# The own-token value product of a recurrent attention moves from GpSimd to ScalarE

## The diff under test

GpSimd's product of values and diagonals is left out of its loop. ScalarE makes the same tile in eight copies, one for each head, each scaled by that head's column of the diagonals; they stand after its copy of the later queries (`later_queries`) in every step and before its work on the gate, the logits and the weights. GpSimd, which no longer waits for the diagonals there, gets a wait for those of the step before ahead of its r·k·u product.

```diff
             def token_products(n):
 
                 s = n % 3
                 pool.wait_ge(token_in[s], 16 * (n // 3 + 1))
+                if n >= 1:
+                    pool.wait_ge(diag_ready, n)
                 pool.tensor_tensor(rku[:, :], rkv[:, s, 0], rkv[:, s, 1], ALU.mult).then_inc(rk_ready, 1)
...
             for n in range(STEPS):
-                s, d = n % 3, n % 2
-                pool.wait_ge(diag_ready, n + 1)
-                pool.wait_ge(value_in[s], 48 * (n // 3 + 1))
-                if n >= 1:
-                    pool.wait_ge(x_ready, n)
-                pool.tensor_tensor(vdiag[:, :].rearrange("p (h d) -> p h d", h=H),
-                                   rkv[:, s, 2].rearrange("p (h d) -> p h d", h=H),
-                                   bc(diag[:, d].unsqueeze(2), [P, H, DH]), ALU.mult).then_inc(vd_ready, 1)
                 if n + 1 < STEPS:
                     token_products(n + 1)
...
+            def own_values(n):
+
+                s, d = n % 3, n % 2
+                act.wait_ge(diag_ready, n + 1)
+                act.wait_ge(value_in[s], 48 * (n // 3 + 1))
+                if n >= 1:
+                    act.wait_ge(x_ready, n)
+                for h in range(H):
+                    cols = slice(h * DH, (h + 1) * DH)
+                    last = act.activation(vdiag[:, cols], rkv[:, s, 2, cols], ACT.Copy, scale=diag[:, d, h:h + 1])
+                last.then_inc(vd_ready, 1)
...
                 later_queries(n)
+                own_values(n)
                 if n < ZP:
```

## What the kernel has to compute

```python
# r, k, v: (2, 8, 768, 48); w, u: (8, 48), all fp32
for t in range(S):                                   # linear attention with decay
    kt, vt, rt = (k[:, :, t], v[:, :, t], r[:, :, t])
    cur = np.einsum('bhd,bhe->bhde', u[None] * kt, vt)
    y[:, :, t] = np.einsum('bhd,bhde->bhe', rt, state + cur)
    state = w[None, :, :, None] * state + np.einsum('bhd,bhe->bhde', kt, vt)
# rows of 8 * 48 = 384 go to a mixture of 8 experts, top 1, each with a capacity of 384 tokens
expert_idx = np.argmax(x @ w_gate, axis=1)           # gate_w: softmax at that index
h = np.maximum(np.einsum('ecd,edf->ecf', disp, w1), 0.0)
out[i] = gate_w[i] * np.einsum('ecf,efd->ecd', h, w2)[expert_idx[i], pos[i]]
# a dense layer follows
h = x @ w_in                                         # 384 -> 2048
return ((h - np.tanh(h)) @ w_out)                    # 2048 -> 384
```

## The kernel as it stood

| what | us |
|---|---|
| time, median of 3 runs | 455.27 (453.57 to 458.18) |
| the profiled execution's own time | 458.12 |
| its span in the profile | 456.1 |
| TensorE busy in the span | 420.8 (92%) |
| VectorE busy | 236.1 (52%) |
| ScalarE busy | 192.0 (42%) |
| GpSimd busy | 166.5 (36%) |

### Profiler output for the unedited kernel

The page is one execution under the profiler, slowest core; times in us unless marked ns, Lnnn a source line. Parts: engine busy times, 40 slices in busy tenths (PEclk is TensorE's granted clock), DMA queues, the critical chain, the costliest instruction groups (busy, mean ns, idle before and its releaser), DMA issues.

```text
span 456.1 us, 8929 instructions
## 1 busy us (share of the span) xinstructions
PE 420.8 (92%) x2947; PEld 417.1 (91%) x2948; DVE 236.1 (52%) x479; ACT 192.0 (42%) x448; POOL 166.5 (36%) x143
## 2 busy tenths in 40 slices
PE   6899999973999999999999989799999999999991
PEld 6799998863999999999999989699999999999991
DVE  6598788887454545546546534233425252515240
ACT  5454547452375575665655752022313231322220
POOL 5666867565063361451632648400100200020002
PEclk9799999956999999999999989799999999999997
DMA  8999998257376757657568450000100100010001
GB/s 239 295 319 300 306 324 262 88 170 245 111 222 227 221 164 237 190 207 258 152 211 262 140 169 5 4 1 0 52 0 0 48 4 0 0 52 0 0 0 57
DMA packets 52315, 63.19 MB, mean 139 GB/s; under 512 B 3712, under 2 KB 48064, under 8 KB 52288
## 3 DMA queue, kind: packets, MB, share of 16 engines
q1 hardware_dynamic: 39408, 52.13, 36.6%
q10 hardware_dynamic: 10912, 5.90, 4.3%
q0 software_dynamic: 1968, 4.83, 3.0%
HBM read 52.71 MB, written 10.13 MB: 138 GB/s over the span
## 4 chain that ended last, share of the span: by engine, by line
PE 74%; issue 11%; POOL 6%; DVE 4%; ACT 2%; DMA 1%; SPq 0%; POOLq 0%; DVEq 0%; ACTq 0%
PE ring L994 11%; PE ring L996 11%; PE ring L995 11%; PE pO L1164 7%; PE pO L1165 7%; PE pO L994 4%; PE pO L996 4%; PE pO L995 4%; POOL w_lo L434 4%; PE pA L1041 2%; PE pY L1072 2%; PE pY L1073 2%; PE pT L1059 1%; PE pA L1042 1%; DMA urow<-u 1%
## 5 line engine op out<-in xcount | busy, mean ns | idle before, releaser
L434 POOL TENSOR_TENSOR w_lo<-raw_weights,w_hi 128x768 fp32r<-128x768 f32 x40 | 73.2, 1840 | 100.5 <-ACT w_hi L537 100.5
L945 DVE SCALAR_TENSOR_TENSOR minus_tanh<-square,ring 128x384 f32<-128x384 f32 x64 | 35.5, 554 | 108.2 <-ACT square L686 84.7
L537 ACT ACTIVATE w_hi<-raw_weights 128x768 fp32r<-128x768 f32 x80 | 66.4, 846 | 34.6 <-DMA raw_weights<-w 34.4
L686 ACT ACTIVATE square<-ring 128x384 f32<-128x384 f32 x64 | 31.4, 491 | 111.5 <-DVE h_hi L953 56.8
L1165 PE MATMUL pO<-w_lo,h_hi 128*128 128x384 f32 x192 | 66.2, 345 | 3.0 <-issue 3.0
L1164 PE MATMUL pO<-w_hi,h_hi 128*128 128x384 f32 x192 | 67.0, 349 | 0.4 <-issue 0.4
L994 PE MATMUL ring<-yT_hi,w_hi 128*128 x192 | 65.7, 342 | 1.8 <-DVEq L939 1.8
L996 PE MATMUL ring<-yT_hi,w_lo 128*128 x192 | 65.7, 342 | 0.0
L995 PE MATMUL ring<-yT_lo,w_hi 128*128 x192 | 65.6, 342 | 0.0
L515 POOL DMA_INDIRECT out<-out_rows,tok x12 | 11.6, 969 | 134.4 <-ACT out_rows L680 131.2
L994 PE MATMUL pO<-h_hi,w_hi 128*128 128x256 f32 x192 | 54.9, 286 | 0.5 <-POOL w_lo L434 0.3
(11 more groups left out here) (149 smaller groups left out, 865.4 us busy)
## 6 DMA issues: line engine op xcount, KB each, us to landing
raw_weights<-w SPq DMA_DIRECT2D x80, 384.0 KB
rkT<-rk_by_feature SPq DMA_DIRECT2D x12, 512.0 KB, 5.9
x_by_slot<-x ACTq DMA_DIRECT2D x9, 576.0 KB, 8.2
rkv<-rkv_by_token SPq DMA_DIRECT2D x12, 384.0 KB, 6.3
x_expert<-x_by_slot SPq DMA_DIRECT2D x8, 576.0 KB, 5.2
rkv<-rkv_by_token SPq DMA_DIRECT2D x12, 192.0 KB, 3.5
vb<-v_by_half SPq DMA_DIRECT2D x24, 96.0 KB, 4.5
x_expert<-x_by_slot ACTq DMA_DIRECT2D x1, 576.0 KB, 7.5
```

What stands on the lines that cost most here:

```text
L434: pool.tensor_tensor(lo, unit_raw(2, k), hi.bitcast(F32), ALU.subtract).then_inc(w2_ready, 1)
L537: act.activation(hi, unit_raw(what, k), ACT.Copy).then_inc(w1_hi if what == 1 else w2_hi, 1)
L686: act.activation(sq[:, i % 2, :], ring[i % 4][:, 0:CAP], ACT.Square, scale=THIRD ** 0.5, accum_out=sqsum[:, bass.ds(t * (2 * FC) + i, 1)]) ...
L945: dve.scalar_tensor_tensor(out=nt[:, i % 2, :], in0=sq[:, i % 2, :], scalar=1.0, in1=ring[i % 4][:, 0:CAP], op0=ALU.subtract, op1=ALU.mult ...
```

## Forecast, written ahead of the run

TensorE was taken to set the pace in steady steps, with ScalarE's copies overflowing its idle time only in the last steps: 455.3 + 3 = 458.3 us, 8 times in 10 between 454.0 and 462.0.

## Timing with the edit

The kernel now needs 1.7% more time.

| what | before | after |
|---|---|---|
| time, median (range), us | 454.58 (451.66 to 458.18) | 462.67 (459.95 to 465.15) |
| ratio after to before, 95% interval | | 1.0168 (1.0127 to 1.0208) |
| the profiled execution's own time, us | 458.12 | 463.98 |
| its span, us | 456.1 | 462.3 |
| TensorE, VectorE busy, us | 420.8, 236.1 | 424.3, 230.3 |

A forecast was written before the change was run, and what follows sets the result against it.

The forecast's parts named there:

- The steady steps keep their length.: In steady steps TensorE sets the pace; eight copies, 2.2 to 2.35 us a step, go into ScalarE's 3.07 us idle.
- A copy costs 0.27 to 0.29 us, estimated from scaled copies twice as wide.: On ScalarE, from 32 state copies at 0.29 us each: one copy 0.27 to 0.29 us, a step's eight 2.2 to 2.35.
- Three sets of copies fill 3.76 us of idle time on ScalarE, and only the rest, 2.8 to 3.3 us, delays the logits copy.: Steps 9 to 11: copies of 6.6 to 7.05 us precede step 9's logits copy, moving it from 86.29 to about 89.4.
- An earlier diagonal gives a few tenths back.: In steps 8 to 10, diagonals come earlier without GpSimd's product and give back a few tenths of a us.
- The delay reaches the end nearly whole.: The late logits copy delays VectorE's second-group routing, last output, last scatters and experts' first rows; about 3 us reaches the end.

## Looking back

### Why the prediction was wrong

The direction was right and the size was not: 458.3 us was forecast, with 462.0 as the upper bound, and 462.67 measured.

The main cause of the slowdown is what the change does in the last steps, in which ScalarE also works for the gate. With the product back on GpSimd in steps 8 to 11 alone, the kernel took 1.001 times the time of before (0.9972 to 1.0047), against 1.0168 with the whole change. In those steps two things act together: eight copies, 1.91 us, on ScalarE's queue, and a GpSimd that starts earlier. The copies are the larger part. With all of them left on ScalarE and only GpSimd's wait for the last output put back, the kernel took 1.0123 times the time of before (1.0076 to 1.017). This interval does not meet that of the product back on GpSimd (each is against the kernel before on its own chip), so the copies of steps 8 to 11 cost some 1.1%, about 5 us.

*The steady steps keep their length.* Right. From the output of step 0 to that of step 6 the kernel took 36.27 us before and 36.03 after.

*A copy costs 0.27 to 0.29 us, estimated from scaled copies twice as wide.* Too high: 96 copies took 22.9 us, 0.24 each. The Trainium skill, "ScalarE: Activation LUTs", section "What ACT_TABLE_LOAD costs", gives an instruction with one pointer operand 186 + 93 ns and 0.833 ns an element, and an overlap of 93 ns back to back; for 48 columns that is an estimate of 319 ns alone and 226 in a row. The trace agrees: 321 ns mean, and (1.91 - 0.32) / 7 = 0.227 us from one to the next. By the prediction's own sum this smaller size would have made the delay shorter, 5.7 less 3.76 us or some 2 us, so the size of the copies was not the error.

*Three sets of copies fill 3.76 us of idle time on ScalarE, and only the rest, 2.8 to 3.3 us, delays the logits copy.* This is the step that failed. From the queries' copy of step 9 to the logits copy took 13.15 us before (73.14 to 86.29) and 20.03 after (74.68 to 94.71): 6.9 us more, though the copies cost less than assumed. The copies did not go into the idle time: of its three parts 0.60 us closed, but 1.14 us grew to 3.38, and the whole to 5.40. The idle time was a wait for TensorE and VectorE, and these waited in turn for what ScalarE now did later. In step 10 the scaled x came late, with it GpSimd's scatter, behind that the decayed keys, and TensorE's state product; the copy of the transposed x came late, and with it the logits. TensorE's waits of 1.29, 1.17 and 1.36 us then took its granted clock to the lower level, 0.54 for most of the step. Step 10 took 12.12 us instead of 8.57. With eight idle products in two of these waits the clock stayed at 1.00 and the step took 9.14 us; half of the gain was lost again behind the last output, where the clock then read 0.50 against 0.57. With the copies of steps 8 to 11 behind the gate's work steps 10 and 11 took 8.26 and 6.62 us, against 12.12 and 8.12, while step 9 grew by 1 us. With GpSimd's keys ahead of its scatters alone, step 10 still took 10.94 us in the one trace: the ways run side by side, and cutting one leaves the others.

*An earlier diagonal gives a few tenths back.* Wrong in sign. VectorE's waits of 0.26 us for GpSimd ahead of its diagonals in steps 8 and 9 did go, but they were outweighed. GpSimd's removed product had also held back its next products until the last output was done. Without it they ran beside VectorE's routing of step 7, whose two-input operations took 3.27 us instead of 1.37, and steps 7 and 8 became 2.1 us longer. With the wait for the last output put back on GpSimd they took 7.51 and 7.02 us, shorter than before the change (8.08 and 7.08). In the collision the routing's reduce, with one input, kept its 0.20 us beside GpSimd, and the operations with two inputs in SBUF took 0.77 and 0.81. That is what the Trainium skill, "SBUF — State Buffer", section "Who interferes with whom", says: a VectorE instruction with two SBUF inputs contends with a GpSimd instruction that reads SBUF, one with a single input outside the two-port modes does not. The trace agrees for these. In step 8 an operation with one input, on 128x5 elements, was held as well: 1.01 us beside GpSimd, 0.17 with the wait put back.

*The delay reaches the end nearly whole.* Right as far as the first expert product: the last output came 8.41 us later, that product 7.69, and the medians differ by 8.1 us. The profiled executions themselves differ by 5.9 us, so the last step of this rests on the medians.

What stays open: only the run with the product back on GpSimd in steps 8 to 11 is separated from the change by its time, so the copies there are shown as the main cause. The finer shares rest on one trace of each kernel: some 2 us for GpSimd's early start, some 6 for the copies, of these 3 for the clock in step 10. How the 6 us part between the order of ScalarE's work and its amount is not shown.

### What to carry to other kernels

Idle time of an in-order engine can be filled only if those it waits for do not wait for it: follow the instruction that ends the gap backwards until the chain leaves the engine. In a stage where several in-order engines hand work to each other, try new work behind the handovers rather than ahead of them (here that shortened two steps and lengthened one, and a gain in time is not shown), and look for a second product that stands behind the delayed one in another engine's queue. When an operation leaves an engine, its waits leave too: ask what now starts earlier, and beside what.

### What the runs showed of the hardware

- A few short waits changed TensorE's clock in the middle of a busy stage. With waits of 1.29, 1.17 and 1.36 us ahead of its state products the granted clock of step 10 was 0.72 in the mean, and these products took 2.00 us; with idle products in front of the last two waits it was 1.00 and they took 1.13.
- VectorE's tiny routing operations, 40 columns and fewer, could cost four times as much beside GpSimd (`onehot`, 0.81 us against 0.20). A larger two-input operation can be held up by several GpSimd instructions in a row: with the copies behind the gate's work the keys' product for A of step 11 (`kwc`) took 3.02 us on VectorE, against 0.68, while GpSimd ran its own key and r·k·u products one after the other.
